# Entry and exit of the last network reordered, and half of its gate products moved to GpSimd

## What was changed

- At the entry, VectorE's product for the gates (`gate2`, which only `results` uses) moves from ahead of step 0 to step 1, and the wait for it (`row_ready`) from ahead of ScalarE's first `keep` to `results`.
- The conversions of the first pair's operands are put in another order, and the fourth mixed operand is written to the buffer of part3 instead of the padding of yT, so that those which don't need the last third of yT come before ScalarE's last `keep_y`.
- `h_second` moves from VectorE to GpSimd, with a semaphore of its own, on which `keep` of part2 and part3 waits.
- At the exit, the last step takes a third projection, ahead of its last two products; the results of block 4 come before VectorE's last `c12`; the very last projection gets a fourth pair of h buffers instead of waiting for the ring.

```diff
+    h2_hi[RING] = sb("h2_hi3", [P, U], fp32r, at=direct_at + 4 * 5 * U)
+    h2_lo[RING] = sb("h2_lo3", [P, U], fp32r)
...
-    mixed = [yT[:, 0, TOKENS:], yT[:, 1, TOKENS:], spare[:, :], yT[:, 2, TOKENS:]]
+    mixed_late = [yT[:, 0, TOKENS:], yT[:, 1, TOKENS:], spare[:, :], yT[:, 2, TOKENS:]]
+    mixed_first = mixed_late[:3] + [part3[:, :]]
+
+    def mixed(p):
+        return mixed_late if p else mixed_first
...
-    FIRST_LOW = [B11, B21, 5 + T1, 5 + T2, B31, B32, 5 + T3, 5 + T4, B22]
+    FIRST_LOW = [B11, 5 + T1, B21, 5 + T2, 5 + T3, B22, 5 + T4, B31, B32]
...
+    taken[-1].append(taken[-1][-1] + 1)
...
+    def h2_at(s):
+        return s % RING if s + 1 < C * FB2 else RING
+
     def held_ready(s):
         n, half = made_in[order[s]]
-        return n * MADE + (MADE_H1 if half else MADE_H0)
+        return (second_made, n + 1) if half else (combined, n * MADE + MADE_H0)
...
+        def h_second(n):
+            pool.wait_ge(combined, n * MADE + MADE_C12)
+            to = held[home[n // FB2 * 2 + 1, n % FB2]]
+            pool.tensor_tensor(to[:, :], part2[:, :], part3[:, :], ALU.mult).then_inc(second_made, 1)
+
         pool.wait_ge(placed_loaded, 16)
         for n in range(QUADS):
+            if n:
+                h_second(n - 1)
             for s in taken[n]:
                 if s % FB2 == FB2 - 1:
                     store_block(s // FB2)
-        for s in tail:
-            if s % FB2 == FB2 - 1:
-                store_block(s // FB2)
+        h_second(QUADS - 1)
+        store_block(C - 1)
...
                 keep_y(j, 0, begin)
                 act.wait_ge(y_copied, j * KM + 2)
                 direct_high(0, B11)
+                mixed_high(0, T1)
                 keep_y(j, 1, begin)
                 act.wait_ge(y_copied, j * KM + 3)
                 direct_high(0, B21)
-                mixed_high(0, T1)
                 mixed_high(0, T2)
+                mixed_high(0, T3)
+                direct_high(0, B22)
+                mixed_high(0, T4)
                 keep_y(j, 2, begin)
                 act.wait_ge(y_copied, j * KM + 4)
                 direct_high(0, B31)
                 direct_high(0, B32)
-                mixed_high(0, T3)
-                mixed_high(0, T4)
-                direct_high(0, B22)
...
-        def keep(n, after, to, of, holder):
+        def keep(n, after, to, of):
             act.wait_ge(product_done, n * PRODUCTS + after)
-            if n:
-                act.wait_ge(combined, (n - 1) * MADE + holder)
+            if n and to is part1:
+                act.wait_ge(combined, (n - 1) * MADE + MADE_H0)
+            elif n:
+                act.wait_ge(second_made, n)
+            elif to is part3:
+                act.wait_ge(x2l, low_count(0, 5 + T4))
             act.activation(to[:, :], of[:, :], ACT.Copy).then_inc(kept, 1)
 
         def h2_high(s):
-            act.wait_ge(combined, held_ready(s))
-            if s >= RING:
+            act.wait_ge(*held_ready(s))
+            if RING <= s and h2_at(s) < RING:
                 act.wait_ge(o_done, s - RING + 1)
-            act.activation(h2_hi[s % RING][:, :], held[home[order[s]]][:, :], ACT.Copy).then_inc(h2h, 1)
+            act.activation(h2_hi[h2_at(s)][:, :], held[home[order[s]]][:, :], ACT.Copy).then_inc(h2h, 1)
...
         def results(u):
+            act.wait_ge(row_ready, 1)
             act.wait_ge(o_done, u * FB2 + FB2)
             for t in (0, 2):
                 result(u, t)
 
         wout_high(0)
-        act.wait_ge(row_ready, 1)
         for n in range(QUADS):
             p, f = divmod(n, FB2)
             alpha = bank[alpha_of(n)]
-            keep(n, AFTER_P1, part1, alpha, MADE_H0)
+            keep(n, AFTER_P1, part1, alpha)
...
-            h2_high(taken[n + 1][0] if n + 1 < QUADS else tail[0])
+            h2_high(taken[n + 1][0] if n + 1 < QUADS else taken[n][2])
+        h2_high(tail[0])
+        results(tail[0] // FB2 - 1)
         for s in tail[1:]:
             h2_high(s)
-            if (s - 1) % FB2 == FB2 - 1:
-                results((s - 1) // FB2)
...
+            if len(taken[n]) > 2:
+                project(taken[n][2])
...
                 mix(0, T1)
+                low_part(0, B11)
                 dve.wait_ge(y_copied, j * KM + 3)
                 mix(0, T3)
                 mix(0, T2)
-                low_part(0, B11)
-                dve.wait_ge(y_copied, j * KM + 4)
+                low_part(0, 5 + T1)
                 mix(0, T4)
                 low_part(0, B21)
-                low_part(0, 5 + T1)
                 low_part(0, 5 + T2)
+                low_part(0, 5 + T3)
+                low_part(0, B22)
+                low_part(0, 5 + T4)
                 low_part(0, B31)
                 low_part(0, B32)
-                low_part(0, 5 + T3)
-                low_part(0, 5 + T4)
-                low_part(0, B22)
...
-        def h_second(n):
-            dve.wait_ge(combined, n * MADE + MADE_C12)
-            to = held[home[n // FB2 * 2 + 1, n % FB2]]
-            dve.tensor_tensor(to[:, :], part2[:, :], part3[:, :], ALU.mult).then_inc(combined, 1)
...
-        dve.wait_ge(placed_loaded, 16)
-        dve.tensor_tensor(gate2[:, :], placed[:, :, 1], placed[:, :, 1], ALU.mult).then_inc(row_ready, 1)
         for n in range(QUADS):
             p, f = divmod(n, FB2)
+            if n == 1:
+                dve.wait_ge(placed_loaded, 16)
+                dve.tensor_tensor(gate2[:, :], placed[:, :, 1], placed[:, :, 1], ALU.mult).then_inc(row_ready, 1)
             if n:
                 c12(n - 1)
-                h_second(n - 1)
...
-            h2_lower(taken[n + 1][0] if n + 1 < QUADS else tail[0])
+            h2_lower(taken[n + 1][0] if n + 1 < QUADS else taken[n][2])
+        h2_lower(tail[0])
+        results(tail[0] // FB2 - 1)
         c12(QUADS - 1)
-        h_second(QUADS - 1)
         for s in tail[1:]:
             h2_lower(s)
-            if (s - 1) % FB2 == FB2 - 1:
-                results((s - 1) // FB2)
```

More of the change, by code:

```diff
@@ L104, in attention_moe_ffn @@
     steep = sb("steep", [P, 1], i32)
-    direct_hi = [sb(f"direct_hi{i}", [P, 5, U], fp32r) for i in range(2)]
-    mixed_hi = sb("mixed_hi", [P, 4, U], fp32r)
-    mixed_lo = sb("mixed_lo", [P, 4, U], fp32r)
+    direct_at = cursor[0]
+    direct_hi = [sb(f"direct_hi{i}", [P, 5, T], fp32r) for i in range(2)]
+    mixed_hi = sb("mixed_hi", [P, 4, T], fp32r)
+    mixed_lo = sb("mixed_lo", [P, 4, T], fp32r)
     yT_at = cursor[0]
@@ L202, in attention_moe_ffn @@
     held = [sb(f"held{i}", [P, U]) for i in range(HELD)]
-    h2_hi, h2_lo = [None] * RING, [None] * RING
+    h2_hi, h2_lo = [None] * (RING + 1), [None] * (RING + 1)
     h2_hi[0] = sb("h2_hi0", [P, U], fp32r)
@@ L255, in attention_moe_ffn @@
     wab_mixed = sem("wab_mixed")
+    second_made = sem("second_made")
     e_ready, sp_ready, dec_ready, grow_ready, x_ready = map(sem, ("e_ready", "sp_ready", "dec_ready", "grow_ready", "x_ready"))
@@ L308, in attention_moe_ffn @@
     (KEPT_P1, KEPT_U2, KEPT_U3), PARTS = range(1, 4), 3
-    (MADE_C11, MADE_C22, MADE_H0, MADE_C12, MADE_H1), MADE = range(1, 6), 5
+    (MADE_C11, MADE_C22, MADE_H0, MADE_C12), MADE = range(1, 5), 4
     S1, S2, A0, A1, A2, V1, V2, S3, DIFF, S4 = range(10)
@@ L312, in attention_moe_ffn @@
     T1, T2, T3, T4 = range(4)
-    FIRST_LOW = [B11, B21, 5 + T1, 5 + T2, B31, B32, 5 + T3, 5 + T4, B22]
+    FIRST_LOW = [B11, 5 + T1, B21, 5 + T2, 5 + T3, B22, 5 + T4, B31, B32]
     LATER_LOW = [B11, B21, B22, B31, B32, 5 + T1, 5 + T2, 5 + T3, 5 + T4]
-    direct_at = {B11: (0, 0), B21: (1, 0), B22: (1, 1), B31: (2, 0), B32: (2, 1)}
+    operand_at = {B11: (0, 0), B21: (1, 0), B22: (1, 1), B31: (2, 0), B32: (2, 1)}
     def low_count(p, which):
@@ L320, in y_cols @@
     def y_cols(p, which, of):
-        k, half = direct_at[which]
+        k, half = operand_at[which]
         return of[:, k, (2 * p + half) * U:(2 * p + half) * U + U]
@@ L792, in mixed_high @@
             act.wait_ge(x2m, 4 * p + (1, 3, 2, 4)[which])
-            act.activation(mixed_hi[:, which, :], mixed[which], ACT.Copy).then_inc(x2h, 1)
+            act.activation(mixed_hi[:, which, :], mixed(p)[which], ACT.Copy).then_inc(x2h, 1)
         def group(j, first=False, last=False):
@@ L871, in _ @@
             alpha = bank[alpha_of(n)]
-            keep(n, AFTER_P1, part1, alpha, MADE_H0)
+            keep(n, AFTER_P1, part1, alpha)
             if n + 1 < QUADS:
                 wab_high(n + 1, 0)
-            keep(n, AFTER_P6, part2, alpha, MADE_H1)
+            keep(n, AFTER_P6, part2, alpha)
             if n + 1 < QUADS:
@@ L880, in _ @@
                 mixed_high(p + 1, T2)
-            keep(n, AFTER_P7, part3, alpha, MADE_H1)
+            keep(n, AFTER_P7, part3, alpha)
             if f == FB2 - 1 and p + 1 < SLOTS:
@@ L1170, in project_tile @@
             cols = slice(P * t, P * t + P)
-            for h, w in ((h2_hi[s % RING], wout_hi), (h2_hi[s % RING], wout_lo), (h2_lo[s % RING], wout_hi)):
```

(28 more changed lines are left out.)

## The program it belongs to

```python
for t in range(S):                                   # B=4, H=8, S=768, D=48
    state = f[t] * state + outer(k[t], v[t])         # f = sigmoid(f_logit)
    y[t] = q[t] @ state
x = y as rows                                        # 3072 tokens x 384
e, g = argmax and its probability of softmax(normed(x) @ normed(emb).T / tau)   # 8 experts
x = g * (relu(x @ w1[e]) @ w2[e])                    # F = 1024
out = ((x @ w_a) * (x @ w_b)) @ w_out                # d_ff = 1536: the last network
```

## Baseline

| | |
|---|---|
| median of three runs | 812.77 us (812.25 to 812.92) |
| profiled execution | 810.94 us, span 809.7 us |
| TensorE busy | 783.3 us, 97% of the span |
| VectorE, ScalarE, GpSimd busy | 527.5, 379.7, 143.5 us |
| share of TensorE in the chain that ended last | 93% |
| 370 to 380 us | TensorE busy 5.73 of 10 us, granted clock 1.00 |
| 380 to 400 us | TensorE busy 18.69 of 20 us, granted clock 0.91 |
| 400 to 780 us | TensorE busy 379.13 of 380 us, VectorE 262.86 us |
| 790 to 800, 800 to 810 us | TensorE busy 10.00 and 5.66 us |

### One profiled run, no edit

The page is one execution under the profiler, slowest core; times in us unless marked ns, Lnnn a source line. Parts: engine busy times, 40 slices in busy tenths (PEclk is TensorE's granted clock), DMA queues, the critical chain, the costliest instruction groups (busy, mean ns, idle before and its releaser), DMA issues.

```text
span 809.7 us, 14770 instructions
## 1 busy us (share of the span) xinstructions
PE 783.3 (97%) x5244; PEld 709.6 (88%) x5245; DVE 527.5 (65%) x922; ACT 379.7 (47%) x720; POOL 143.5 (18%) x209
## 2 busy tenths in 40 slices
PE   5999999799999999997999999999999999999998
PEld 4899997699999999996888888888888888888897
DVE  6788887756453554555788778666766766676442
ACT  4777774546453544444444445433443443344232
POOL 5544441413223232100000001100200100010011
PEclk9999999799999999999999999999999999999999
DMA  9677761555442452520111111201201110120011
GB/s 226 177 200 203 199 205 49 153 197 175 175 153 81 156 185 88 192 81 21 41 53 44 40 40 49 69 21 40 79 25 34 60 59 20 40 79 20 0 40 40
DMA packets 60096, 77.05 MB, mean 95 GB/s; under 512 B 12785, under 2 KB 49678, under 8 KB 58894
## 3 DMA queue, kind: packets, MB, share of 16 engines
q1 hardware_dynamic: 55694, 65.37, 26.8%
q0 software_dynamic: 4352, 11.04, 4.3%
HBM read 66.92 MB, written 9.48 MB: 94 GB/s over the span
## 4 chain that ended last, share of the span: by engine, by line
PE 93%; DVE 2%; ACT 2%; issue 1%; DMA 1%; POOL 0%; ACTq 0%; DVEq 0%
PE sums L1172 9%; PE high_banks L1172 9%; PE sums L1112 9%; PE low_banks L1101 6%; PE scores L1101 6%; PE scores L1165 6%; PE scores L1166 6%; PE scores L1164 6%; PE low_banks L1164 5%; PE low_banks L1166 5%; PE low_banks L1165 5%; PE high_banks L1112 4%; PE scores L939 3%; PE sums L955 3%; PE high_banks L928 3%; PE sums L946 2%
## 5 line engine op out<-in xcount | busy, mean ns | idle before, releaser
L647 POOL DMA_INDIRECT out<-out_sb,placed x24 | 24.8, 1031 | 452.6 <-ACT out_sb L859 446.8
L848 ACT ACTIVATE part<-scores 128x512 f32<-128x512 f32 x72 | 43.1, 598 | 129.6 <-DVE part L1643 86.4
L1530 DVE TENSOR_TENSOR wab_lo<-wab_raw,wab_hi 128x640 fp32r<-128x640 f32 x72 | 59.0, 820 | 13.0 <-ACT wab_hi L782 13.0
L854 ACT ACTIVATE h_hi<-held 128x512 fp32r<-128x512 f32 x72 | 43.4, 626 | 48.9 <-DVE held L1639 36.3
L1652 DVE TENSOR_TENSOR h_lo<-held,h_hi 128x512 fp32r<-128x512 f32 x72 | 49.3, 686 | 20.9 <-ACT h_hi L854 20.9
L1514 DVE SCALAR_TENSOR_TENSOR h_lo<-low_banks,h_hi 128x432 fp32r<-128x432 f32 x32 | 19.3, 605 | 56.1 <-ACT h_hi L769 55.8
L782 ACT ACTIVATE wab_hi<-wab_raw 128x640 fp32r<-128x640 f32 x72 | 52.6, 732 | 1.9 <-DVE wab_raw L1525 1.9
L1164 PE MATMUL low_banks<-direct_hi,wab_hi 128*128 128x512 f32 x132 | 51.8, 392 | 1.1 <-issue 1.0
L848 ACT ACTIVATE part<-low_banks 128x512 f32<-128x512 f32 x36 | 21.6, 599 | 65.0 <-DVE part L1643 39.0
L1166 PE MATMUL low_banks<-direct_hi,wab_lo 128*128 128x512 f32 x132 | 51.9, 393 | 0.0
L1165 PE MATMUL low_banks<-yT_lo,wab_hi 128*128 128x512 f32 x132 | 51.8, 392 | 0.0
(11 more groups left out here) (261 smaller groups left out, 2189.6 us busy)
## 6 DMA issues: line engine op xcount, KB each, us to landing
wab_raw<-in_wab SPq DMA_DIRECT2D x36, 384.0 KB, 3.6
w_raw<-in_w SPq DMA_DIRECT2D x8, 1536.0 KB, 6.3
w_raw<-in_w SPq DMA_DIRECT2D x32, 384.0 KB, 4.7
tok<-in_tok SPq DMA_DIRECT2D x48, 192.0 KB, 3.2
qk_all<-in_chan SPq DMA_DIRECT2D x48, 192.0 KB, 3.3
xd<-xst SPq DMA_DIRECT2D x24, 192.0 KB, 1.9
wout_raw<-in_wout SPq DMA_DIRECT2D x1, 1536.0 KB, 6.7
wout_raw<-in_wout SPq DMA_DIRECT2D x1, 768.0 KB, 4.3
```

The source lines that it names most:

```text
L647: pool.indirect_dma_start(out=out, out_offset=bass.IndirectOffsetOnAxis(ap=placed[:, u * B + t, 0:1].bitcast(i32), axis=0), in_=out_sb[:, ...
L848: act.activation(to[:, :], of[:, :], ACT.Copy).then_inc(kept, 1)
L854: act.activation(h2_hi[s % RING][:, :], held[home[order[s]]][:, :], ACT.Copy).then_inc(h2h, 1)
L1530: dve.tensor_tensor(wab_lo[n % 2][:, blocks, :], wab_raw[n % 2][:, 6 * part:6 * part + 5, :], wab_hi[n % 2][:, blocks, :].bitcast(fp32), A ...
```

## Expected

The prediction took TensorE to bound the last network, so only its gaps at entry and exit could be won. Entry 5.8 us and exit 1.0 us, with nothing for the middle, made 6.8 us: 806.0 us, range 804.8 to 808.2.

## Timing with the edit

The edit saved 1.0% of the run time.

The changed kernel takes 804.26 us (median of four runs, 803.31 to 806.07), the kernel before, run beside it, 812.85 us (812.25 to 813.54). The ratio is 0.9897, 95% interval 0.9877 to 0.9916: 1.0% faster. The profiled executions are nearer together: 810.94 us before, 804.04 us after, 6.9 us.

A forecast was written before the change was run, and what follows sets the result against it.

The forecast's parts named there:

- the wait for the gate product: Entry: ScalarE's first keep waits 2.98 us for VectorE's gate product, last in its queue, leaving TensorE idle 3.77 us.
- The entry's size: Entry of the last network: 4.3 us from the fourth product's earlier start plus 1.5 us up to the restart, 5.8 us.
- the start of the fourth product: Entry: the fourth product starts at about 376.3 us instead of 380.63, a gain of 4.3 us.
- the loss from the lower clock: Entry, fourth product to restart: 3.6 us instead of 5.07 without the half-clock matmuls, another 1.5 us gained.
- The middle: The 36 steps: GpSimd's product takes 1.28 us instead of 0.69 but ends 0.6 us early enough; nothing counted.
- The way to a slower kernel: Middle: GpSimd's product takes over 2 us, 35 steps lose some 0.3 us each, about 816 us; chance of slower 0.04.
- the relief of VectorE: Last network: taking work off VectorE wins nothing by itself, since TensorE is the bound.
- The exit: End of the last network: waits of 0.76 us and 0.46 us go, a new one of about 0.3 us comes; 1.0 us gained.
- the new wait: Exit: the third projection waits about 0.3 us for its low part.
- the sum: Whole kernel: entry 5.8 us plus exit 1.0 us, 6.8 us gained, so 806.0 us.
- the range around it: Whole kernel: 804.8 to 808.2 us around 806.0 us; chance of faster 0.93, same 0.03.

## Looking back

### Why the mechanism was right and the time was not

**The main cause of the gain is the queue at the entry of the last network.** Before, ScalarE's first copy out of PSUM waited for the product for the gates, 0.18 us of work that nothing there needed, and that product stood behind a mix, eight conversions and a piece of w_out in VectorE's queue: 5.9 us of work that began only when the last third of the activations had been written. TensorE stood idle 3.77 us and then ran its matmuls at the lower of its two clock levels, 0.43 us apart instead of 0.23, until 383.7 us. The timeline of the kernel before shows the queue and the slow pace:

```profile
373.87 0.69 DVE L1547 TENSOR_TENSOR yT<-yT 128x512 f32<-128x512 f32 x1 [2.80 <-ACT yT L774]
...
378.69 0.69 DVE L1552 TENSOR_TENSOR yT_lo<-yT,direct_hi 128x512 fp32r<-128x512 f32 x1
379.30 0.55 DVE L1535 TENSOR_TENSOR wout_lo<-wout_raw,wout_hi 128x384 fp32r<-128x384 f32 x1
379.76 0.18 DVE L1656 TENSOR_TENSOR gate<-placed 128x24 f32<-128x24 f32 x1
...
382.07 0.63 PE L1164 MATMUL low_banks<-direct_hi,wab_hi 128*128 128x512 f32 x1
382.50 0.63 PE L1165 MATMUL low_banks<-yT_lo,wab_hi 128*128 128x512 f32 x1
```

With the gate product moved to the second step and the conversions moved ahead, the fourth product starts at 376.40 us instead of 380.63 and the restart after the third copy comes at 379.97 instead of 385.70. That is 5.82 us of the 6.98 us by which the last network became shorter. With the whole entry put back, the last network was 5.64 us longer again and the kernel as slow as before (811.32 against 811.31 us).

**The two halves of the entry replace each other.** The prediction named the wait for the gate product as the cause. That was right but not complete. Moving the gate product alone shortened the last network by 4.39 us and the median by 4.8 us; the new order with the gate product in its old place was only 0.94 us longer than the full change. Either shortens what the first copy waits for, so most of the gain comes with whichever is done first.

**The entry's size was forecast at 5.8 us and measured at 5.82.** This was no luck, since every term came from a row: the start of the fourth product from the pace of the matmuls (376.3 forecast, 376.40 measured), the loss from the lower clock from the difference between 5.07 us and what the same 12 matmuls take at full pace and a copy (3.57 us measured).

**The middle was said to cost nothing, and the move of the product cost 1.0 us there.** The prediction took GpSimd's product as 1.28 us, started right behind its operand, and compared that with the 2.0 us that lie between the operand and the next copy in a later step. In step 1 TensorE lost 0.62 us and a slow restart. There the room is at most 0.8 us (the operand ends at 384.99 us, and the copy came at 385.78 with the product on VectorE, which it waited for even then), less than 1.29 us; and the product took 1.80 us, because VectorE was in the middle of an instruction with both operands in SBUF. The way to a slower kernel that the prediction named (35 steps that lose 0.3 us each) didn't come: such a wait occurred once. With the product back on VectorE the middle, from the restart in step 0 to the first projection of the last step, was 1.00 us shorter, the exit 0.33 us longer, and the last network 0.67 us shorter. So this part of the change is a small loss, and the relief of VectorE won nothing, as was forecast.

That the middle came out only 0.15 us longer than in the kernel before is luck: savings that the prediction had no term for made up for the rest. One is a wait of 0.26 us at 632 us for the low part of an h block. It went in every kernel built on the changed one, with the product on either engine, and stayed with the gate product moved alone, so the engine of the product isn't its cause; which edit is wasn't tried.

**The exit was put at 1.0 us and gave 1.31.** Ahead of two projections TensorE had waited 0.76 us, for the scaling of the results of block 4, and 0.46 us, for the last h block. Both waits went, with the slow restarts behind them, and the new wait was 0.16 us, not 0.3. With the exit put back alone the last network was 1.40 us longer.

**The failed step is the level that the sum was taken from, and the range around it.** The prediction read its terms, 6.8 us in all, from the trace of one execution that had taken 810.94 us. It took them off 812.77 us, the median of three timed runs, as if the 1.8 us between the two would stay. They didn't: after the change the traced execution took 804.04 us and the median was 804.26 us, 0.2 us apart. So the traces differ by 6.90 us, as the sum said (6.98 us in the last network), and the medians by 8.59 us. The lower end of the range lay only 1.2 us below the forecast: it held the doubts about the terms and left out the spread of the runs, which is larger. Later runs show how high the level was. 28 further runs of the kernel before have a median of 811.35 us (810.31 to 812.97), and only 7 of them took 812.25 us, the lowest of the first four, or more. From the median of all 32, 811.58 us, the sum gives 804.8 us, against 804.62 us measured in ten runs. A second comparison of the two kernels showed 6.16 us; the intervals of the two, 6.8 to 10.0 us and 5.6 to 8.0 us, overlap. Why the first four runs were all high isn't shown: their clocks aren't on record.

**The higher times of the kernel before come with a lower mean clock, and that comes with the idle time at the entry.** Of its 28 later runs, 14 had a mean clock of 0.991 or 0.992, as the traced execution had (0.992), and a median of 811.0 us; the other 14, at 0.987 to 0.989, had 812.3 us. With the entry put back into the changed kernel, 7 of 11 runs were at 0.987 to 0.989. In the five kernels without the idle time of 3.8 us, none of 30 runs was below 0.991. This suggests that in half of the runs of the kernel before the slow stretch at the entry was longer than in its trace, and that the forecast of 5.8 us, right for the trace, was too small for those runs by about 1.3 us. It isn't shown: no run at 0.989 or below has a trace. Nor do the traces explain why the kernel with the entry put back was no faster than the kernel before, though its last network was 1.34 us shorter in its trace.

**Other differences between runs lie ahead of the change.** Two traces of the changed kernel have the same last network (425.03 and 424.99 us) and begin it 1.64 us apart. Soon after the experts begin, at about 165 us, one was already 1.48 us behind: TensorE had waited 0.94 us for the third gather of tokens, where the other trace has no such wait, and the granted clock from 150 to 160 us was 0.66 instead of 0.84. Such a late start shortens the measured gain where it falls on runs of the changed kernel; whether the 6.16 us of the second comparison come from that isn't shown.

### What to carry to other kernels

An instruction that an engine's first copy waits for costs the whole queue in front of it, not its own duration: look at where it stands in the other engine's program and at what that program waits for. At a change of stages, order the conversions by when their input exists, so that little is left behind the last input; an idle time taken away there also takes away the slow pace behind it. And where the terms of a forecast come from a trace, ask how the traced execution stands to the timed runs: if it lies below all of them, as here by 1.3 us, the difference belongs into the range, and so does the spread of the runs, since the change may take part of it away.

### What the runs showed of the hardware

A product on GpSimd and an instruction of VectorE that read two operands from SBUF each held each other up, in either order: GpSimd's 1.29 us became 1.80 us behind a VectorE instruction already running, and VectorE's 0.82 us became 1.50 us and ended 0.69 us behind the end of GpSimd's. An addition of VectorE with one operand in PSUM that ran from 386.43 us, within GpSimd's product, kept its 0.69 us. The Trainium skill, "SBUF — State Buffer", section "SBUF: two separate sides", calls the port pair that the two engines share an exclusive lock that the first one holds for its whole instruction, and counts among the users VectorE instructions with two SBUF inputs against a GpSimd instruction that reads SBUF. The trace agrees: the rest of VectorE's 0.83 us (0.65 us) and 1.29 us make 1.94 us, and 1.80 us was measured; the rest of GpSimd's product in step 2 (0.81 us) and 0.82 us make 1.63 us, against 1.50 us. What makes the difference of 0.13 to 0.14 us isn't shown.

Two executions of the same kernel can spend different times at the lower clock in the same stage: the granted clock was 0.84 and 0.66 over the same 10 us. Together with a wait of 0.94 us for a gather this moved everything behind it by 1.5 us.
